# Placing the diagonal blocks of the inverses: ScalarE copies in place of SBUF-to-SBUF transfers, in a fused delta-rule attention and two-MoE-layer kernel

### Which function is being tuned?

```python
def _attn_ref(q, k, v, beta):
    k_n = k / (np.linalg.norm(k, axis=-1, keepdims=True) + 1e-06)
    state = np.zeros((B, H, D, D))
    for t in range(S):
        kt, vt, bt = (k_n[:, :, t], v[:, :, t], beta[:, :, t, None])
        y[:, :, t] = np.einsum('bhd,bhde->bhe', q[:, :, t], state)
        v_old = np.einsum('bhde,bhd->bhe', state, kt)
        state = state + bt[:, :, :, None] * np.einsum('bhd,bhe->bhde', kt, vt - v_old)

def _moe_ref(x, w_gate, w_val, w_out):      # d_ff = 1536
    g = x @ w_gate
    return (g * (1.0 / (1.0 + np.exp(-g))) * (x @ w_val)) @ w_out

def _moe2_ref(x, w_in, w_out):              # d_ff = 2048
    h = x @ w_in
    return np.where(h > 0.0, h, np.exp(np.minimum(h, 0.0)) - 1.0) @ w_out
```

### What was edited?

ScalarE copies each 32-partition block of `Wt` to its place; `solve` waits for the copies (`placed`), and so does the next `turn` before it overwrites `Wt`. In round 0 block 0 is copied ahead of `take_couplings(0)` and blocks 1 to 3 behind it. In rounds 1 to 5 blocks 0 and 1 are copied at the end of step `begin` on ScalarE, blocks 2 and 3 at the end of the step behind it; `begin` is the step in which SyncE issued the transfers. All 24 transfers and their waits go from SyncE's program.

```diff
-        def place_inverse(eng, r, i):
-            o, c = slice(LB * i, LB * i + LB), LB * (i % 2)
-            m = MB if i < 2 else MA
-            eng.dma_start(m[o, r % RING, 0, :, c:c + LB], Wt[o]).then_inc(d_w, 16)
+        def place_of(r, i):
+            return (MB if i < 2 else MA)[LB * i:LB * i + LB, r % RING, 0, :, LB * (i % 2):LB * (i % 2) + LB]
...
-            def place_inverses(r):
-                sp.wait_ge(turned, 2 * r + 1)
-                for i in range(NB):
-                    place_inverse(sp, r, i)
...
             load_queries()
-            place_inverses(0)
             fetch_blocks(1)
...
-                if t == BUILD[1] - 1:
-                    place_inverses(1)
-                for r in SOLVE:
-                    if t == SOLVE[r] + SPAN[r]:
-                        place_inverses(r)
...
             def turn(r):
                 dve.wait_ge(inv, 2 * STEPS * (r + 1))
-                after(dve, d_w, 16 * NB * r)
+                after(dve, placed, NB * r)
...
+            def place(r, *blocks):
+                act.wait_ge(turned, 2 * r + 1)
+                if r == 0:
+                    act.wait_ge(zeros, 3)
+                for i in blocks:
+                    copy(place_of(r, i), Wt[LB * i:LB * i + LB]).then_inc(placed, 1)
...
+            place(0, 0)
             take_couplings(0)
+            place(0, 1, 2, 3)
             take_corners(0)
...
+                for r in BUILD:
+                    begin = SOLVE[r] + SPAN[r] if r in SOLVE else BUILD[r] - 1
+                    if t == begin:
+                        place(r, 0, 1)
+                    if t == begin + 1:
+                        place(r, 2, 3)
...
-                pe.wait_ge(d_w, 16 * NB * (c // 2 + 1))
+                pe.wait_ge(placed, NB * (c // 2 + 1))
```

More of the change, by code:

```diff
@@ L236, in program @@
                                                   sem("e_s"), sem("e_y"))
-        d_first, d_q, d_kq, d_kv, d_bet, d_go, d_gi, d_w = (sems("d_first", FIRST), sems("d_q", 2), sems("d_kq", 2 * RING), sem("d_kv"), sem("d_bet"),
-                                                         sem("d_go"), sem("d_gi"), sem("d_w"))
+        d_first, d_q, d_kq, d_kv, d_bet, d_go, d_gi = (sems("d_first", FIRST), sems("d_q", 2), sems("d_kq", 2 * RING), sem("d_kv"), sem("d_bet"),
+                                                         sem("d_go"), sem("d_gi"))
         d_k, d_qa, d_ahead, d_low = sems("d_k", 2 + len(AHEAD)), sem("d_qa"), sems("d_ahead", len(AHEAD)), sem("d_low")
@@ L244, in program @@
         norms, nv_ready, inv, turned = sem("norms"), sem("nv_ready"), sem("inv"), sem("turned")
+        placed = sem("placed")
         b_e, b_u = sem("b_e"), sem("b_u")
```

### What did one profiled run look like?

One profiled execution on the slowest core, in us unless ns is written; L12 is line 12 of the kernel. 1 busy time (PEld: TensorE's weight loads), 2 busy tenths in 40 slices (PEclk: granted clock), 3 DMA queues, 4 the chain that ended last, 5 costly groups with the idle time before them and its releaser, 6 DMA issues.

```text
span 1027.2 us, 22130 instructions
## 1 busy us (share of the span) xinstructions
PE 985.8 (96%) x9766; PEld 813.7 (79%) x9766; DVE 650.4 (63%) x1070; ACT 427.9 (42%) x647; POOL 22.9 (2%) x25
## 2 busy tenths in 40 slices
PE   6779989999998999999999999999999999999998
PEld 6677868777787787778788888888888888888887
DVE  7748946996798697777345565554554555445444
ACT  4336354454444445434545454333333333333322
POOL 3201000000000000000000000000000000000000
PEclk8879989999999999999999999999999999999999
DMA  6954854851683286236235751101001010010000
GB/s 167 200 150 137 238 135 123 211 146 51 205 201 95 79 211 167 55 126 175 72 101 176 234 174 49 38 1 62 0 1 62 1 62 1 1 62 0 32 1 31
DMA packets 76575, 103.50 MB, mean 101 GB/s; under 512 B 49680, under 2 KB 49808, under 8 KB 76272
## 3 DMA queue, kind: packets, MB, share of 16 engines
q1 hardware_dynamic: 74448, 99.07, 34.4%
q10 hardware_dynamic: 2032, 3.02, 1.0%
HBM read 81.10 MB, written 13.11 MB: 92 GB/s over the span
## 4 chain that ended last, share of the span: by engine, by line
PE 78%; DVE 12%; issue 3%; ACT 2%; SPq 2%; DMA 1%; ACTq 1%; POOL 0%; DVEq 0%; POOLq 0%
PE pU L1021 33%; PE pD L1021 21%; PE pC L1021 14%; PE pF L1021 10%; DVE area L574 3%; DVE area L578 2%; DVE w_lo L641 2%; DMA w_raw<-w 1%; ACT area L785 1%; SPq L283 1%; DVE area L546 1%; DVE h_lo L664 1%; DVE h_raw L660 1%; ACTq L295 1%; DVE area L634 1%
## 5 line engine op out<-in xcount | busy, mean ns | idle before, releaser
L670 DVE TENSOR_SCALAR eh_raw<-pU 128x512 f32<-128x512 f32 x96 | 66.3, 691 | 174.7 <-PE pU L1021 174.5
L891 ACT ACTIVATE eh_raw<-eh_raw 128x512 f32<-128x512 f32 x96 | 60.7, 632 | 188.4 <-DVE eh_raw L670 188.4
L1021 PEld LDWEIGHTS pC<-area 32*32 32x32 f32 (+5 forms) x4992 | 87.9, 126 | 43.4 <-issue 35.2
L1021 PE MATMUL pC<-area 32*32 32x32 f32 (+6 forms) x4992 | 96.5, 215 | 21.3 <-issue 7.6
L1021 PE MATMUL pU<-x_hi,w_hi 128*128 128x512 f32 x288 | 115.5, 401 | 0.0
L1021 PE MATMUL pU<-x_hi,w_lo 128*128 128x512 f32 x288 | 112.8, 392 | 0.0
L1021 PE MATMUL pU<-x_lo,w_hi 128*128 128x512 f32 x288 | 112.8, 393 | 0.0
L785 ACT ACTIVATE w_hi<-w_raw 128x1152 fp32r<-128x1152 f32 x72 | 83.9, 1165 | 69.1 <-DMA w_raw<-w 69.1
L1021 PE MATMUL pU<-x_hi,e_hi 128*128 128x512 f32 x288 | 112.1, 389 | 0.0
L1021 PE MATMUL pU<-x_hi,e_lo 128*128 128x512 f32 x288 | 112.1, 389 | 0.0
L1021 PE MATMUL pU<-x_lo,e_hi 128*128 128x512 f32 x288 | 112.1, 389 | 0.0
(11 more groups left out here) (123 smaller groups left out, 1731.4 us busy)
## 6 DMA issues: line engine op xcount, KB each, us to landing
w_raw<-w SPq DMA_DIRECT2D x72, 576.0 KB, 3.9
area<-kv SPq DMA_DIRECT2D x12, 768.0 KB, 5.6
e_raw<-w SPq DMA_DIRECT2D x16, 384.0 KB, 4.5
area<-kq SPq DMA_DIRECT2D x9, 512.0 KB, 6.7
x<-y SPq DMA_DIRECT2D x6, 768.0 KB, 5.9
x_raw<-x SPq DMA_DIRECT2D x6, 768.0 KB, 5.8
area<-kq SPq DMA_DIRECT2D x11, 384.0 KB, 8.1
area<-area SPq DMA_DIRECT2D x24, 128.0 KB, 3.6
```

Source lines behind the costliest of these rows:

```text
L670: ops.tensor_scalar_min(eh_raw[:, t % 3], pU[:, t % 2], 0.0).then_inc(low_done, 1)
L891: nc.scalar.activation(h, h, ACT.Exp).then_inc(exp_done, 1)
L1021: return nc.tensor.matmul(out, lhsT, rhs, start=start, stop=stop)
```

### How long did it take before?

| | |
|---|---|
| measured times, us | 1035.56, 1026.13, 1034.67 (median 1034.67) |
| profiled execution, us | 1028.93 |
| its span, us | 1027.2 |
| granted TensorE clock, mean | 0.978 |
| PE busy | 985.8 us (96%) |
| DVE busy | 650.4 us (63%) |
| ACT busy | 427.9 us (42%) |
| packets under 512 B, of all | 49680 of 76575 |
| weight load `w_raw<-w`, issue to landing | 3.9 us median |
| placing transfers `area<-area`, issue to landing | 3.6 us median, 2.6 to 8.4 |

### Did it help?

Slower: a run takes 0.74% more time than it did.

The changed kernel takes 1039.96 us (median of 20 runs) against 1032.33 us (median of 20 runs) of the kernel before: a ratio of 1.0074, with a 95% interval from 1.006 to 1.0089. It is slower by about 7.6 us. The profiled execution took 1044.81 us, the slowest of the 20, and that of the kernel before 1028.93 us, one of its faster ones; so the two traces lie 16 us apart, twice as far as the medians.

The account below looks back on a forecast made before the run. The prediction took TensorE, busy for 986 of 1027 us, to bound the kernel. Gains of 3 and 2 us less a 1.5 us charge put it 3 to 4 us under the profiled 1028.9, at 1025 us, range 1016 to 1034.

Parts of the forecast that it names:

- the classes: Chances for the whole kernel's time: over 1% faster 0.42, within 1% 0.53, over 1% slower 0.05.
- 25 us in all, mostly in idle time: 24 ScalarE copies of 32x1024, estimated at 1.05 us each, 25 us in all, would run mostly in ScalarE's idle time.
- The charge for step 6: In step 6 two copies, 2.1 us, stand directly before couplings that TensorE already awaits 1.41 us; charged 1.5 us.
- The clock: At round 4's late load, TensorE's granted clock was 0.79: 2.2 us idle and about 1.2 us of slower matmuls.
- The late weight load of round 4: Without four SyncE issues ahead of it, the weight load leaves up to 5 us earlier; 3 us counted as gain.
- Round 0, 2 us to be had: In round 0, shorter corner-product gap if small packets delay instruction fetch, and earlier fetches and weight loads; 2 us counted.
- The strongest way to the other side: Copies delay couplings and gate activation each round, three times 2 us and more, lower clock: 1042 us; over 1% slower 0.05.
- The sum: Whole kernel: 3 + 2 - 1.5, so 3 to 4 us under the profiled 1028.9, near 1025 us.

### Why was the prediction wrong?

The prediction was 1025 us, counted from the profiled 1028.9 us, with a range of 1016 to 1034. The median was 1039.96 us against 1032.33 us of the kernel before: 0.74% slower (ratio 1.0074, 1.006 to 1.0089), where it was forecast to be faster. A change within 1% either way had been given 0.53, so the classes left room for this outcome and the time and its direction did not.

Stretches below go from the start of VectorE's gated product of one step to that of another; step `t` is one slice of the first feed-forward layer. In each of rounds 1 to 5 a first pair of copies stands at the end of one step (6, 17, 27, 36, 47) and a second pair at the end of the next.

**The main cause.** ScalarE runs its instructions in program order, and the copies of 1.05 us each were put at the ends of steps, two at a time, ahead of copies that TensorE awaits: the couplings of a round and the read-out of the down product's banks (`take_y`). In the trace of the changed kernel the stretches that hold them are 1.8 us (step 6 to 8), 4.6 us (18 to 20), 1.2 us (36 to 37) and 3.95 us (48 to 50) longer. With the same 24 copies, those of rounds 1 to 5 moved behind the corner copies of the build step, the kernel took 1028.40 us, a ratio of 0.9984 (0.9966 to 1.0002) to the kernel before, against 1.0074 for the changed one. With rounds 2 to 5 not placed at all, neither by transfer nor by copy, it took 1028.88 us (0.9995, 0.9973 to 1.0017). So neither the amount of ScalarE's work nor the missing transfers costs the time; the order does. The Trainium skill, "PSUM — Partial Sum Buffer", section "Engine vs sequencer instructions", states that "ScalarE/VectorE/GpSimdE queues are strict FIFO"; the trace agrees, with the couplings of round 2 starting 6.75 us behind the gated product of step 18, after two copies and a table load, where they had started 3.81 us behind it.

**The step that failed: "25 us in all, mostly in idle time."** The price of a copy was right (1.054 us measured, 1.05 estimated). That the copies run in idle time was held from ScalarE's total, 428 of 1027 us busy, and from the places in round 0 and step 6; the four later rounds were put at nothing. In steps 17 to 19 ScalarE also takes the next round's square root and loads its tables twice, 1.28 us each; in the kernel before it idled only 0.65 and 0.54 us from there to the couplings, and 4.3 us of copies were put in. (The Trainium skill, "ScalarE: Activation LUTs", section "What ACT_TABLE_LOAD costs", gives 1283 ns for the load itself; the trace agrees, with 1.28 us.) In steps 36 and 48 `take_y` stands right behind a pair, and TensorE's next down product waited for it, 1.76 and 2.31 us. All of this stood in the code and the trace of the kernel before.

**The charge for step 6, 1.5 us,** had the right size: the stretch from step 6 to 8 took 20.67 to 21.25 us in the four kernels of this case that have a pair there, and 18.23 to 19.93 us in the other four. It was one of four such places.

**The clock was counted for what is gained and not for what is lost.** The wait of 2.60 us at step 19 was followed by 6 us at a granted clock of 0.50 to 0.52, the lower of the two levels (1.2 GHz). Between steps 18 and 20 the waits of TensorE grew by about 1.8 us and the stretch by 4.6 us; the other 2.7 us are slower matmuls. Likewise in step 48: a wait of 2.3 us, a stretch of 13.29 us in place of 9.34, of which 1.6 us are slower matmuls.

**The late weight load of round 4, 3 us to be had,** was right in mechanism, and in size for that stretch. SyncE issued four transfers ahead of a weight load there; without them the load left 3.5 us after the gated product of step 37 in place of 6.4, ScalarE waited 1.75 us for the slice in place of 8.01, and the stretch from step 37 to 39 took 15.04 us in place of 17.99. The two kernels that keep the transfers took 17.99 and 19.10 us there, the six that do not 13.65 to 15.79. In whole times such a gain does not stand out: the kernel without transfers or copies in rounds 2 to 5 is not measurably faster than the kernel before.

**Round 0, 2 us to be had,** was mis-sized too; it was worth nothing that can be measured. The gap of 2.92 us in the corner products was put down to the small packets. The 2 us did not come back with the placing transfers gone: in the kernel with the copies of rounds 1 to 5 behind the corner copies, round 0's transfers are gone as well, and the gap is 2.95 us (granted clock from 40 to 50 us 0.80; before 0.77):

```profile
45.88 3.10 PE L1020 MATMUL pC<-area 32*32 32x32 f32 x118 [2.95 <-issue]
```

In the changed kernel it was 1.53 us only because the products ahead of it ended later, at a clock of 0.50; the corner products went on at 46.38 us for 45.57. With round 0 alone changed the kernel took 1031.04 us, a ratio of 1.0004 (0.9988 to 1.002). The block fetches behind the placing transfers, in pieces of 128 bytes too, now leave earlier (from 38.02 us on in the changed kernel, 45.66 before) and move about the time of the gap. So whether small packets as such hold up TensorE there stays open.

**The strongest way to the other side** was copies that delay the couplings and the gate in several rounds with a lower clock behind each gap, at 1042 us, given 0.05. The couplings and the clock were named rightly and the time was near. The read-out of `y`, 1.2 and 3.95 us, was not named.

**The sum, mended:** 1.8 + 4.6 + 1.2 + 3.95 - 2.95 is 8.6 us from the two traces; the medians differ by 7.6. The traces lie 16 us apart, so that the sum comes near the medians is in part luck. Left out is the stretch from step 28 to 30, 1.8 us longer in the changed kernel's trace: with the same pairs at the ends of steps 27 and 28 another kernel took 19.09 us there, the kernel before 18.73, the changed one 20.57, and in that last trace the weight slice landed late (its rounding began 2.6 us behind the gated product of step 28, in the seven others 0.0 to 1.2 us).

**What is not settled.** With the first pairs alone moved behind the corner copies the kernel took 1030.57 us (ratio 1.0000, 0.9973 to 1.0027), with the second pairs alone moved 1034.70 us (1.0049, 1.0024 to 1.0073). The stretches above do not explain this difference: their sums, with 28 to 30 counted too, are 2.3 and 1.8 us above the kernel before. With a single pair moved, from step 18 to behind the corners of step 19, it took 1040.85 us (1.0103, 1.0078 to 1.0129, six runs), no better than the change itself, where 1035 to 1037 was expected. Its stretch from step 18 to 20 gave back 1.4 us, which such medians cannot show.

### What carries over to other kernels?

When work moves to an engine with idle time, do not ask how busy the engine is but what stands right behind the new instructions in its order, in each place where they are put, and who waits for that; steps with a rare extra (a table load, a read-out of a finished block) have to be looked up one by one. Put the new work behind the last awaited copy of its step, as late as its own reader allows: the same 24 copies cost 7.6 us at the ends of the steps and nothing that can be measured with those of rounds 1 to 5 behind the corner copies. Issues on a shared queue can show at one place only: here about 3 us in the trace at round 4, and nothing that the times of the whole kernel can show. A gap that no semaphore explains does not have to go with the transfer beside it: the gap in round 0 stayed at 2.95 us without the placing transfers.

### What was unexpected of the hardware?

A wait of TensorE does not always cost clock. In the kernel before it waited 2.46 us for the corner copies of round 3, and the granted clock stayed at 1.00 (busy time by stretch, TensorE first and the granted clock behind the last bracket; the second row holds the wait):

```profile
324.00:327.00 3.00, 3.00 (x124) 2.47 (x109) 2.86 (x7) 1.22 (x2) 0.00 (x0) 1.00 0.03 5
327.00:330.00 3.00, 0.54 (x23) 0.33 (x23) 1.22 (x2) 2.37 (x5) 0.00 (x0) 1.00 0.58 160
330.00:333.00 3.00, 3.00 (x68) 2.33 (x60) 2.03 (x4) 0.00 (x0) 0.00 (x0) 1.00 0.12 42
```

In the changed kernel a wait of 1.93 us at step 28 also left it at 1.00, while 2.60 us at step 19 was followed by 0.52 and 0.50, and 2.31 us at step 48 by 0.57 over the next four us (493 to 497). So a wait of about 2 to 3 us cost its own length alone at some places and 1.6 or 2.7 us more at others, and its length alone does not tell which.

The cost of an issue on SyncE's queue also varies: each of the 24 transfers of the same size took between 0.62 and 5.66 us to issue in the kernel before.
